# A second feed-forward layer on one core: the weight rounding moves inside each group, the new operands are split in another order, and the last group is interleaved with the first batch of the next stage

## What was changed

On ScalarE, `round_w_out` stands behind `square_of_p` and ahead of `copy_u2`, where it stood behind `square_of_s` and ahead of `copy_u3`. On VectorE, the splits of the new x operands are spread over the last group of a twin and the first group of the next one in another order, and in those groups and all groups after 16 `make_c22` stands ahead of `gate_of_s`. The gate of S in the last two groups is made by a Relu and a Square on ScalarE and one combined operation on VectorE, with no clip. On TensorE, the first three parts of batch 0 of the next stage (`out_1`, `out_2`, `out_6`) stand between the products of the last group; the rest of a batch is in `out_rest`, and loads, roundings and splits about this place are in another order.

```diff
@@ sync
+                if n == GROUPS - 1:
+                    load_g(2)
                 if n > 0:
                     store_gp(n - 1)
                 if 0 < n < GROUPS - 1:
                     store_gs(n - 1)
...
                     load_w_out(1)
                     load_g(0)
                     load_g(1)
-            load_g(2)
             load_g(3)
             load_g(4)
-            store_gs(GROUPS - 2)
             load_g(6)
             load_g(5)
             load_g(7)
             store_gp(GROUPS - 1)
+            store_gs(GROUPS - 2)
             store_gs(GROUPS - 1)
@@ tensor: groups() now ends with group GROUPS - 2, and then
+            def last_group_and_first_batch():
+
+                n = GROUPS - 1
+                p3(n - 1)
+                p2(n)
+                p6(n)
+                out_1(0)
+                p7(n)
+                out_2(0)
+                p4(n)
+                out_6(0)
+                p3(n)
+                out_rest(0)
...
+            def out_1(b):
...
                 pe.wait_ge(g2_split, b + 1)
+                if q == 0 and t == 1:
+                    pe.wait_ge(gate_p, GROUPS - 1)
...
+            def out_2(b):
...
+                if q == 0 and t == 0:
+                    pe.wait_ge(c12_made, GROUPS - 2)
@@ scalar
             def square_of_s(n):
 
-                act.wait_ge(clip_s, n + 1)
-                act.activation(sq_sb, sq_sb, ACT.Square, bias=half[:, 0:1], scale=0.5).then_inc(square_s, 1)
+                if n < GROUPS - 2:
+                    act.wait_ge(clip_s, n + 1)
+                    act.activation(sq_sb, sq_sb, ACT.Square, bias=half[:, 0:1], scale=0.5).then_inc(square_s, 1)
+                else:
+                    act.wait_ge(c12_made, n + 1)
+                    act.wait_ge(gate_s, n)
+                    act.activation(sq_sb, gs_sb[n % 2], ACT.Relu, bias=half[:, 0:1], scale=0.5).then_inc(clip_s, 1)
+                    act.wait_ge(clip_s, n + 1)
+                    act.activation(sq_sb, sq_sb, ACT.Square).then_inc(square_s, 1)
@@ scalar, group(n)
                 if n > 0:
                     square_of_p(n - 1)
+                if LATE < n < GROUPS - 1:
+                    round_w_out(n - 1 - LATE)
...
                 copy_u2(n)
                 if last:
                     round_xx(U + 1, "T2")
-                if n > 0:
+                if 0 < n < GROUPS - 1:
                     square_of_s(n - 1)
-                if LATE < n < GROUPS - 1:
-                    round_w_out(n - 1 - LATE)
                 copy_u3(n)
@@ scalar, behind the groups
             round_w_out(FPAIRS - 2)
+            square_of_s(GROUPS - 2)
             square_of_p(GROUPS - 1)
             round_g2(2)
             round_w_out(FPAIRS - 1)
-            round_g2(3)
-            square_of_s(GROUPS - 1)
-            for b in range(4, BATCHES):
+            for b in range(3, BATCHES):
                 round_g2(b)
+                if b == 5:
+                    square_of_s(GROUPS - 1)
@@ vector, group(n)
+                spread = first or last or n > LATE
                 if 0 < n <= LATE:
                     clip_of_p(n - 1)
                 if n > 0:
                     make_c12(n - 1)
                 if last:
-                    rest_of_xx(U + 1, "B21")
+                    rest_of_xx(U + 1, "B11")
+                if first:
+                    rest_of_xx(U, "T3")
                 if n > 0:
                     clip_of_s(n - 1)
                     gate_of_p(n - 1)
                 if first:
+                    rest_of_xx(U, "T4")
                     rest_of_xx(U, "B22")
                 if last:
+                    rest_of_xx(U + 1, "B21")
                     rest_of_xx(U + 1, "T2")
-                if n == GROUPS - 1:
-                    rest_of_g2(0)
-                elif n > 0:
+                if n > 0 and not spread:
                     gate_of_s(n - 1)
-                if LATE < n < GROUPS - 1:
+                if n > LATE:
                     rest_of_w_out(n - 1 - LATE)
                 if U + 1 < TWINS and 2 < p < 7:
                     make_t(U + 1, p - 2)
                 make_c22(n)
+                if spread:
+                    gate_of_s(n - 1)
                 if GROUPS - 5 < n < GROUPS - 2:
                     make_gs(n - (GROUPS - 4))
-                if last:
-                    rest_of_xx(U + 1, "T3")
                 if p == FPAIRS - 2 and U + 1 < TWINS:
                     rest_of_xx(U + 1, "T1")
-                    rest_of_xx(U + 1, "B11")
-                if last:
-                    rest_of_xx(U + 1, "T4")
+
+            def last_group():
+
+                rest_of_g2(0)
+                make_c12(GROUPS - 2)
+                gate_of_p(GROUPS - 2)
+                make_c22(GROUPS - 1)
+                rest_of_g2(1)
+                make_c12(GROUPS - 1)
+                make_gs(2)
+                rest_of_w_out(FPAIRS - 2)
+                rest_of_g2(2)
+                make_gs(3)
+                rest_of_w_out(FPAIRS - 1)
+                rest_of_g2(3)
+                make_gs(4)
+                gate_of_p(GROUPS - 1)
+                rest_of_g2(4)
+                make_gs(5)
+                gate_of_s(GROUPS - 2)
+                rest_of_g2(5)
+                make_gs(6)
+                gate_of_s(GROUPS - 1)
```

More of the change, by code:

```diff
@@ L491, in _ @@
                 load_g(b)
-                if b > 8 and b % 4 == 1:
+                if b > 8 and b % 4 == 2:
                     store_out(b // 4 - 2)
@@ L683, in groups @@
                 p1(0)
-                for n in range(GROUPS):
+                for n in range(GROUPS - 1):
                     if n > 0:
@@ L688, in groups @@
                     p6(n)
-                    if n + 1 < GROUPS:
-                        p5(n + 1)
+                    p5(n + 1)
                     p7(n)
-                    if n + 1 < GROUPS:
-                        p1(n + 1)
+                    p1(n + 1)
                     p4(n)
-                p3(GROUPS - 1)
+            def last_group_and_first_batch():
[10 more added lines that the diff above has]
+                out_rest(0)
             def out_part(b, i, k, bank, start, free=None):
@@ L709, in out_part, with out_banks, out_6, out_rest @@
                 return mm
-            def batch(b):
+            def out_banks(b):
+                t = b // (FPAIRS // 2)
+                return (ps[:, k, :].rearrange("p (h n) -> p h n", h=2) for k in Y_BANKS[t % 2])
+            def out_1(b):
                 t, q = divmod(b, FPAIRS // 2)
-                y1, y26, y57, y34 = (ps[:, k, :].rearrange("p (h n) -> p h n", h=2) for k in Y_BANKS[t % 2])
+                y1, y26, y57, y34 = out_banks(b)
                 pe.wait_ge(g2_split, b + 1)
+                if q == 0 and t == 1:
+                    pe.wait_ge(gate_p, GROUPS - 1)
+                if q == 0 and t >= 2:
+                    pe.wait_ge(s1_made, t - 1)
+                out_part(b, A11, B11, y1[:, 0, :], True).then_inc(part_done, 1)
+            def out_2(b):
+                t, q = divmod(b, FPAIRS // 2)
+                y1, y26, y57, y34 = out_banks(b)
+                if q == 0 and t == 0:
+                    pe.wait_ge(c12_made, GROUPS - 2)
+                if q == 0 and t >= 2:
+                    pe.wait_ge(e_made, 4 * (t - 2) + 1)
+                out_part(b, A12, B21, y26[:, 0, :], True)
+            def out_6(b):
+                y1, y26, y57, y34 = out_banks(b)
+                out_part(b, S2, T2, y26[:, 1, :], False).then_inc(part_done, 1)
+            def out_rest(b):
+                t, q = divmod(b, FPAIRS // 2)
+                y1, y26, y57, y34 = out_banks(b)
                 if q == 0 and t == 0:
@@ L719, in batch @@
                     pe.wait_ge(gate_p, GROUPS)
[L720 to L726, removed]
                 if q == 0 and t >= 2:
@@ L771, in _ @@
             groups()
-            for b in range(BATCHES):
-                batch(b)
+            last_group_and_first_batch()
+            for b in range(1, BATCHES):
+                out_1(b)
+                out_2(b)
+                out_6(b)
+                out_rest(b)
         @block.scalar
@@ L1180, in gate_of_s @@
                 dve.wait_ge(square_s, n + 1)
-                dve.tensor_tensor(gs_sb[n % 2], gs_sb[n % 2], sq_sb, ALU.max).then_inc(gate_s, 1)
+                if n < GROUPS - 2:
+                    dve.tensor_tensor(gs_sb[n % 2], gs_sb[n % 2], sq_sb, ALU.max).then_inc(gate_s, 1)
+                else:
+                    dve.scalar_tensor_tensor(gs_sb[n % 2], gs_sb[n % 2], 1.0, sq_sb,
+                                             ALU.max, ALU.min).then_inc(gate_s, 1)
             def rest_of_w_out(p):
@@ L1340, in _ @@
             rest_of_xx(0, "B22")
-            for n in range(GROUPS):
+            for n in range(GROUPS - 1):
                 group(n)
[L1343 to L1358, removed]
+            last_group()
+            for b in range(6, BATCHES):
                 if b + 1 < BATCHES:
```

(2 more changed lines are left out.)

## The computation

```python
def _moe2_ref(x, w_in, w_out):          # x 2304 x 512, w_in 512 x 2048, w_out 2048 x 512
    h = x @ w_in
    beta = 1.0
    neg = h <= -beta
    pos = h >= beta
    g = np.where(pos, h, np.where(neg, 0.0, (h + beta) ** 2 / (4.0 * beta)))
    return g @ w_out
```

## Where the time went without the edit

| what | value |
|---|---|
| median of three runs | 826.04 us |
| time of the profiled execution | 826.26 us |
| its span on the core | 824.4 us |
| TensorE matmul (PE) busy | 798.5 us, 97% |
| TensorE weight load (PEld) busy | 783.1 us, 95% |
| VectorE (DVE) busy | 553.3 us, 67% |
| ScalarE (ACT) busy | 316.4 us, 38% |
| mean granted clock of TensorE | 0.995 |

### Its profile

One profiled execution on the slowest core, in us unless ns is written; L12 is line 12 of the kernel. 1 busy time (PEld: TensorE's weight loads), 2 busy tenths in 40 slices (PEclk: granted clock), 3 DMA queues, 4 the chain that ended last, 5 costly groups with the idle time before them and its releaser, 6 DMA issues.

```text
span 824.4 us, 14601 instructions
## 1 busy us (share of the span) xinstructions
PE 798.5 (97%) x6094; PEld 783.1 (95%) x6094; DVE 553.3 (67%) x933; ACT 316.4 (38%) x400; POOL 0.7 (0%) x6
## 2 busy tenths in 40 slices
PE   7899999999999999999999999999888999999998
PEld 6899999999999999999999998998887999999998
DVE  6788557636655654754456678678667998877882
ACT  4544332213323231311335446446567443333330
POOL 0000000000000000000000000000000000000000
PEclk8999999999999999999999999999999999999999
DMA  6643253333424423452232422423855565444420
GB/s 218 197 149 102 64 202 120 115 109 109 170 96 170 132 87 112 132 218 90 90 134 83 156 113 108 180 110 109 300 189 188 167 173 143 132 136 134 138 88 28
DMA packets 74370, 113.16 MB, mean 137 GB/s; under 512 B 6208, under 2 KB 47168, under 8 KB 74304
## 3 DMA queue, kind: packets, MB, share of 16 engines
q1 hardware_dynamic: 73872, 111.44, 39.9%
q10 hardware_dynamic: 432, 0.79, 0.2%
HBM read 69.21 MB, written 42.99 MB: 136 GB/s over the span
## 4 chain that ended last, share of the span: by engine, by line
PE 80%; DVE 9%; ACT 4%; issue 4%; DMA 2%; SPq 0%; ACTq 0%; DVEq 0%
PE ps L596 8%; PE ps L598 7%; PE ps L597 7%; PE ps L579 7%; PE ps L577 7%; PE ps L578 7%; PE ps L706 6%; PE ps L708 6%; PE ps L707 6%; PE ps L630 5%; PE ps L633 5%; PE ps L632 5%; DMA raw<-k_blocks 1%; PE ps L538 1%; ACT w_hi L892 1%
## 5 line engine op out<-in xcount | busy, mean ns | idle before, releaser
L819 ACT ACTIVATE raw<-ps 128x384 f32<-128x384 f32 x96 | 47.2, 492 | 260.8 <-PE ps L579 250.2
L596 PE MATMUL ps<-xg_hi,w_hi 128*128 128x384 f32 x384 | 130.2, 339 | 3.4 <-DVE xg_lo L1093 3.4
L597 PE MATMUL ps<-xg_lo,w_hi 128*128 128x384 f32 x384 | 128.3, 334 | 0.0
L598 PE MATMUL ps<-xg_hi,w_lo 128*128 128x384 f32 x384 | 128.3, 334 | 0.0
L577 PE MATMUL ps<-xg_hi,w_hi 128*128 128x384 f32 x380 | 127.0, 334 | 0.0
L579 PE MATMUL ps<-xg_hi,w_lo 128*128 128x384 f32 x380 | 127.0, 334 | 0.0
L578 PE MATMUL ps<-xg_lo,w_hi 128*128 128x384 f32 x380 | 126.9, 334 | 0.0
L706 PE MATMUL ps<-w_hi,xg_hi 128*128 128x256 f32 x334 | 94.7, 284 | 0.6 <-DVE xg_lo L1204 0.6
L707 PE MATMUL ps<-w_lo,xg_hi 128*128 128x256 f32 x334 | 94.5, 283 | 0.0
L708 PE MATMUL ps<-w_hi,xg_lo 128*128 128x256 f32 x334 | 94.5, 283 | 0.0
L1075 DVE CAST xg_hi<-raw 128x384 fp32r<-128x384 f32 x96 | 34.3, 357 | 76.8 <-PE ps L598 76.7
(11 more groups left out here) (104 smaller groups left out, 1493.9 us busy)
## 6 DMA issues: line engine op xcount, KB each, us to landing
g_scratch<-raw SPq DMA_DIRECT2D x48, 384.0 KB, 2.3
raw<-g_scratch SPq DMA_DIRECT2D x144, 128.0 KB, 2.4
sums<-raw SPq DMA_DIRECT2D x16, 896.0 KB, 5.2
raw<-sums SPq DMA_DIRECT2D x16, 896.0 KB, 4.6
raw<-w_in SPq DMA_DIRECT2D x24, 256.0 KB, 3.0
raw<-w_out SPq DMA_DIRECT2D x24, 256.0 KB, 3.7
raw<-q_blocks SPq DMA_DIRECT2D x18, 256.0 KB, 4.9
raw<-v_blocks SPq DMA_DIRECT2D x18, 256.0 KB, 2.9
```

The source lines that it names most:

```text
L596: pe.matmul(bank, wh, gh, start=(s == 0), stop=False)
L597: pe.matmul(bank, wh, gl, start=False, stop=False)
L598: mm = pe.matmul(bank, wl, gh, start=False, stop=(s == CHUNKS - 1))
```

## Forecast, written ahead of the run

The prediction took TensorE, busy 97% of the span, to bound the kernel, so only its pauses in layer 2 could be won. Sum: 826.0 - 9.8 - 3 - 1 + 2.5 = 814.7 us, range 810.5 to 819.

## Measured

New time over old: 0.9878, so faster.

The changed kernel takes 816.04 us (median of four runs, 815.77 to 816.48) against 826.08 us before on the same chip (825.87 to 826.35): a ratio of 0.9878, 95% interval 0.9866 to 0.9890, or 10.0 us less. The profiled execution takes 816.48 us.

The account below looks back on a forecast made before the run.

Parts of the forecast that it names:

- Late groups: Six groups of layer 2 that round a w_out pair: rounding in ScalarE's idle time gains 1.64 us each, 9.8 together.
- Twin borders and last group: At x operand changes and in the last group: of 1.9 us u2-copy and 1.3 us P-gate waits, about 3 go.
- The interleaving itself: Batch parts between the last group's products: only 1 us gained, as VectorE is almost saturated behind that group.
- The late first load: Group 17: first w_out load, issued behind group 15's gate S store, lands late for ScalarE; 2.5 us lost once.

## Afterwards

### Why the prediction was right

The main cause of the 10.0 us is the new order in the six groups that also round a weight pair. These late groups, 17 to 22, took 8.92 us each and take 7.30 us now, apart from one pause in the first of them. With this part alone, put into the kernel before, the time fell from 826.4 to 818.9 us, although TensorE then lost 2.6 us to the load of the first pair, which came late. By the distances of its matmuls' starts TensorE had lost 9.8 us in these groups. TensorE bounds the kernel, runs the same 6094 matmuls in both, and only its pauses could be won. Point by point:

- **Late groups, 9.8 us gained: right in size.** The reason given was that the rounding of 1.69 us stands ahead of the copy of u3 and would fit into ScalarE's idle time ahead of the copy of u2. That is half of it. With ScalarE's move undone the kernel took 821.3 us, and with VectorE's order undone in those groups 821.6 us, against 816.0 us with both. Both are needed because C22 stands behind the split of the pair on VectorE: the split waits for the rounding, and with the gate of S ahead of it also for the square of S, which now ends later.
- **Twin borders and last group, about 3 us: too small.** The prediction took nearly all of the 3.2 us that the list of waits shows there. By the distances of its matmuls' starts TensorE lost 2.4 us at each of the two borders and loses nothing now, 4.7 us in all (before rounding); the last group, with the interleaving, went from 1.7 to 0.6 us. The direction was right. The step that failed is that the sum took the rows of waits, 1.9 and 1.3 us, as what TensorE loses. They are idle time behind modelled ends: a wait of 0.65 us in that list was 0.82 us beyond the regular distance of two matmuls, and the first matmul behind it cost 0.1 us more. Some pauses at the borders were not in those two rows at all. Before, VectorE stood ahead of the split of B21, and the gate of P behind it came late; product P1 of the next group waited for that gate:

```profile
563.07 0.96 DVE L1140 TENSOR_TENSOR xg_lo<-raw,xg_hi 128x768 fp32r<-128x768 f32 x1 [1.27 <-ACT xg_hi L843]
...
564.41 0.95 DVE L1168 TENSOR_TENSOR raw<-ps,raw 128x768 f32<-128x768 f32 x1
...
565.42 0.45 PE L630 MATMUL ps<-xg_hi,w_hi 128*128 128x384 f32 x1 [0.65 <-DVE raw L1168]
```

  In the fence above, of the kernel before (timeline), L1140 is the split, L1168 the gate of P and L630 the first matmul of that P1. The change puts a split whose operand is ready (B11) there and B21 behind the gate.
- **The interleaving itself, 1 us: near, and not settled by time.** The kernel without the new last group and its gates took 817.7 us, but its four runs lie between 816.6 and 819.0 us; by the two traces the last group and the batches behind it lose 1.0 us less with it. VectorE does stay the pace behind the last group: the first batches lose 1.7 us, as before.
- **The late first load, 2.5 us lost once: the mechanism was right, the size was off.** The reason given was that the load goes out behind the store of a gate which now stands later, while ScalarE wants the pair earlier. It cost 5.5 us by the trace and 5.1 us by the run in which the load alone was issued earlier, 811.0 against 816.0 us. Two things were off in the term. The rounding could start 5.4 us after the issue of the load and not 4.6, and ScalarE was ready for the pair 1.5 us after that issue, where the term comes to about 2 us; so ScalarE stood 3.9 us, and TensorE lost 3.9 us with the restart. And the granted clock fell to 0.50 after the pause, which the term did not have: matmuls started 0.32 us apart where 0.17 is regular, and that cost another 1.6 us.

The prediction of 814.7 us was only 1.3 us off by luck, because two errors of opposite sign partly cancelled: 4 us were counted for borders, last group and interleaving where the traces show 5.7, and 2.5 us against it for the late load where they show 5.5.

The Trainium skill (TensorE: Matmul & The Clock Gate, What's actually happening) states that TensorE's clock has two levels, 1.2 and 2.4 GHz, and goes to the lower one when the engine has been idle. The trace agrees as to the levels and the order of events: 0.50 in two full microseconds after the pause, 1.00 before it and again from 584 us on. But here the clock fell some 1.2 us after TensorE had started again.

### What to carry to other kernels

In a pipeline of engines that each run in order, look at every consumer behind the long work that is to fill one engine's slack. Here the rounding on ScalarE and the gate of S on VectorE had to change places together: the rounding's move alone brought 0.7 of 1.6 us a group and the gate's move alone nothing, and with either of the two undone the kernel took 5.2 and 5.6 us more. Work that is moved to an earlier place wants its data earlier: look up when its load is issued, what stands ahead of it in the queue, and how long this load takes in this stretch (5.4 us here), which the median over all loads of its kind (4.6 us) does not tell. Count what the bounding engine loses by the distance of its instructions' starts; a list of waits shows less (0.65 us where 0.82 us were lost). And a pause on TensorE can be paid again in the clock after it: here 4.0 us without a matmul start were followed by 1.6 us lost at the lower clock.

### What was not expected of the hardware

In layer 2, up to the last products, the lower clock came only at the longest pauses of TensorE, in group 17 of three kernels: the changed one, the one with VectorE's order in the late groups undone, and the one without the new last group. There its matmuls stood 3.91 to 3.98 us apart across the pause. In the changed kernel and in the one without the new last group the clock fell 1.2 and some 0.7 us after the restart, and the starts stayed 0.32 us apart for 3.2 us. In the one with VectorE's order undone it fell while TensorE still stood, about 0.7 us ahead of the restart at 580.03 us by the 0.67 in the window below, and the starts stayed 0.32 us apart for 5.4 us. The window (its granted clock stands behind the busy times):

```profile
579.00:580.00 1.00, 0.00 (x0) 0.00 (x0) 0.00 (x0) 1.00 (x3) 0.00 (x0) 0.67 0.99 315
```

In the profiled executions, pauses of 2.66 us (only the late groups changed) and 2.15 us (ScalarE's move undone) left the granted clock at 1.00.

The four runs of the changed kernel with the first load issued earlier, which has no such pause, lie within 0.15 us; those of each of the five kernels with a pause in group 17 lie within 0.6 to 2.5 us. In four of these five the slowest run has the lowest mean granted clock, or shares it: 0.990 in the run of 822.61 us against 0.998 in that of 820.32 us, both with VectorE's order undone. That fits a clock that falls for a longer or shorter time behind the pause, but it does not show it: the kernel before has only the short waits of its late groups there, and yet seven runs of it, timed beside these kernels, lay 1.3 us apart and seven others 1.4 us.
